# Attention, DFT and MLP on one core: orders of the copies behind the head loop and of batch 1's last cosine products

### What is the reference?

```python
def _moe_ref(x, w_ch1, w_ch2):            # x: 2 x 768 x 512, the attention's output
    X = np.fft.fft(x, axis=1)
    X = np.fft.fft(X, axis=2)
    mixed = np.real(X).astype(np.float32)
    u = x + mixed
    mu = np.mean(u, axis=-1, keepdims=True)
    var = np.mean((u - mu) ** 2, axis=-1, keepdims=True)
    un = (u - mu) / np.sqrt(var + 1e-06)
    ch = np.maximum(un @ w_ch1, 0.0) @ w_ch2
    return (u + ch).astype(np.float32)
```

### What does the change do?

It moves four calls in the programs of ScalarE and VectorE and one in TensorE's; no instruction is added or removed. On ScalarE the high part of the fourth half transform is copied ahead of batch 1's last even and odd parts, and batch 1's edge row behind the fifth. On VectorE the low part of the third comes ahead of the last folds, and that of the fifth ahead of the odd low part. On TensorE the cosine products of batch 1's third tile pair stand between the transposes of the third and the fourth normalized row tile.

```diff
@@ ScalarE, behind the head loop
+            half_high(0, 3)
             high_even_last()
             high_odd_last()
-            half_high(0, 3)
-            high_edge(1)
...
             half_high(0, 4)
+            high_edge(1)
             high(0)
             high(1)
             sine_part(0, 0)
@@ TensorE, batch 1
             sine_part(1, 0)
             sine_part(1, 1)
             norm_transpose(2)
+            cosine_part(1, 2)
             norm_transpose(3)
-            cosine_part(1, 2)
             sine_part(1, 2)
             edge_row(1)
@@ VectorE, behind the head loop
             keep_edge(0)
+            half_low(0, 2)
             last_sum()
             last_even()
             last_difference()
             last_odd()
-            half_low(0, 2)
             fold_edge()
             half_low(0, 3)
             last_even_low()
+            half_low(0, 4)
             last_odd_low()
-            half_low(0, 4)
             edge_low()
```

### Where does the old version spend its time?

One profiled execution on the slowest core, in us unless ns is written; L12 is line 12 of the kernel. 1 busy time (PEld: TensorE's weight loads), 2 busy tenths in 40 slices (PEclk: granted clock), 3 DMA queues, 4 the chain that ended last, 5 costly groups with the idle time before them and its releaser, 6 DMA issues.

```text
span 712.8 us, 10752 instructions
## 1 busy us (share of the span) xinstructions
PE 701.6 (98%) x3730; PEld 604.6 (85%) x3730; DVE 405.8 (57%) x825; ACT 336.5 (47%) x680; POOL 325.8 (46%) x315
## 2 busy tenths in 40 slices
PE   7999999999999998999999999999999999999998
PEld 4999999999999887888888888888888888888887
DVE  6999999999999577242121221212424566845443
ACT  5999999999999463232111111111232534222111
POOL 6788888899989687453000000110044545211100
PEclk9999999999999999999999999999999999999999
DMA  6566445435341224130000001010012120000002
GB/s 184 136 172 174 118 129 147 110 100 152 95 123 32 60 60 117 56 88 21 1 1 0 1 1 44 33 49 1 1 44 89 45 67 16 1 29 16 16 30 88
DMA packets 41352, 47.18 MB, mean 66 GB/s; under 512 B 16118, under 2 KB 29268, under 8 KB 41300
## 3 DMA queue, kind: packets, MB, share of 16 engines
q1 hardware_dynamic: 37860, 42.37, 20.7%
q0 software_dynamic: 3296, 4.09, 2.5%
q10 hardware_dynamic: 144, 0.05, 0.0%
HBM read 29.23 MB, written 3.15 MB: 45 GB/s over the span
## 4 chain that ended last, share of the span: by engine, by line
PE 91%; POOL 3%; DVE 3%; issue 2%; DMA 0%; ACT 0%; POOLq 0%; DVEq 0%; ACTq 0%
PE PS L1079 21%; PE PS L1081 20%; PE PS L1080 20%; PE PS L1172 8%; PE PS L1224 4%; PE PS L1223 4%; PE PS L1242 4%; PE PS L1243 4%; PE PS L1334 1%; PE PS L1190 1%; DVE X L1450 1%; PE PS L1259 1%; PE PS L1185 1%; POOL OS L647 1%; DMA const<-in_projb_dram 0%
## 5 line engine op out<-in xcount | busy, mean ns | idle before, releaser
L1628 DVE SCALAR_TENSOR_TENSOR HL<-PS,HH 128x512 fp32r<-128x512 f32 x48 | 33.1, 690 | 157.3 <-ACT HH L1065 157.3
L1065 ACT ACTIVATE HH<-PS 128x512 fp32r<-128x512 f32 x48 | 28.7, 598 | 186.8 <-PE PS L1081 186.8
L954 ACT ACTIVATE E<-PS,bias,factor 128x768 f32<-128x768 f32 x96 | 95.5, 995 | 10.5 <-DVE factor L1476 6.0
L1482 DVE TENSOR_TENSOR ETL<-PS,ETH 128x384 fp32r<-128x384 f32 x192 | 97.2, 548 | 0.2 <-ACT ETH L941 0.2
L1473 DVE TENSOR_REDUCE negmax<-PS 128x1 f32<-128x768 f32 x96 | 90.8, 946 | 8.6 <-PE PS L1224 8.5
L941 ACT ACTIVATE ETH<-PS 128x384 fp32r<-128x384 f32 x192 | 84.1, 493 | 0.9 <-PE PS L1172 0.5
L1172 PE MATMUL PS<-ident,E 128*128 128x128 f32 x576 | 79.8, 273 | 0.5 <-DVE ETL L1482 0.3
L1079 PE MATMUL PS<-W2H,HH 128*128 128x512 f32 x192 | 75.4, 393 | 1.9 <-DVE HL L1628 1.9
L1079 PE MATMUL PS<-UTH,W 128*128 128x512 f32 x192 | 75.7, 394 | 0.0
L1081 PE MATMUL PS<-W2H,HL 128*128 128x512 f32 x192 | 75.4, 393 | 0.0
L1080 PE MATMUL PS<-W2L,HH 128*128 128x512 f32 x192 | 75.3, 392 | 0.0
(11 more groups left out here) (216 smaller groups left out, 1535.9 us busy)
## 6 DMA issues: line engine op xcount, KB each, us to landing
RAW<-in_moe_w_ch_dram SPq DMA_DIRECT2D x32, 256.0 KB, 2.8
QK<-in_qk_dram SPq DMA_DIRECT2D x16, 384.0 KB, 4.1
VR<-in_v_dram SPq DMA_DIRECT2D x16, 192.0 KB, 2.7
QM<-TOPH SPq DMA_DIRECT2D x15, 192.0 KB, 2.8
KM<-TOPL SPq DMA_DIRECT2D x15, 192.0 KB, 3.1
TOPL<-QM SPq DMA_DIRECT2D x15, 192.0 KB, 3.2
TOPH<-TOPH SPq DMA_DIRECT2D x15, 192.0 KB, 3.4
out_dram<-fin SPq DMA_DIRECT2D x11, 256.0 KB, 2.0
```

Source lines behind the costliest of these rows:

```text
L954: nc.scalar.activation(E[:, tile % NE, :], s_bank(tile)[:, 0:S], ACT.Exp, bias=bias[:, t:t + 1], scale=factor[:, t:t + 1], accum_out=esum[ ...
L1482: nc.vector.tensor_tensor(ETL[where], blocks(ring(unit_no[kind, h, t])[:, 0:HC]), ETH[where].bitcast(F32), ALU.subtract).then_inc(emptied[ ...
```

### How fast was the old version?

| | |
|---|---|
| median of 3 runs | 711.29 us |
| the profiled execution's own time, its span | 714.56 us, 712.8 us |
| PE busy, share of the span | 701.6 us, 98% |
| DVE, ACT, POOL busy | 405.8, 336.5, 325.8 us |
| granted TensorE clock, mean | 0.998 |
| PE waited 240 to 270 us: for ACT OS, DVE THL, DVE UTL | 1.0, 0.4, 0.4 us |
| granted clock 270 to 279, 279 to 283, 283 to 287 us | 1.00, 0.57, 1.00 |

### Did it help?

The edit hardly moved the run time (-0.23%).

After the change the median is 710.27 us (708.87 to 711.13, 15 runs) against 711.71 us for the kernel before, measured beside it (710.42 to 715.08, 15 runs). The ratio is 0.9977, with a 95% interval of 0.9969 to 0.9986: about 1.6 us, or 0.23%, faster (the two medians differ by 1.44 us). The profiled executions differ by three times as much, 708.1 against 712.8 us of span, and most of that isn't the change's, as the first experiment shows.

The account below looks back on a forecast made before the run. TensorE was taken to bound the stretch; the first gap's 0.7 us counted, most of the second saving did not: 711.29 - 0.7 = 710.6 us, range 708.9 to 711.7.

Parts of the forecast that it names:

- First gap: TensorE's waits at batch 0's first cosine and sine products, for two low parts; sooner copies were to save 0.7 us.
- Second gap: TensorE's 0.35 us idle before the fourth row's transposes; seven cosine products fill it, TensorE about 1.15 us sooner in all.
- second saving: About 0.45 us from filling idle time before the fourth row's transposes; most was to be lost waiting for HL in the MLP.
- The reading of the long update: At VectorE's first update of X, 6.69 us against 0.67 later: VectorE is held off while GpSimd works.
- way to faster: VectorE slips into a break of GpSimd's weight splits, the wait and slow stretch go: 707 us possible.
- strongest way to slower: At TensorE's longer wait for HL: more time at the low clock, nine further slow matmuls, 1.8 us, giving 712.4 us.

Follow-up runs that it names:

- the first experiment: The kernel before, run again with no edit: 711.72 us median of 12, ratio 1.0003 (95% interval 0.9992 to 1.0013).

### Why was the prediction mostly right in its time, and wrong in one step?

The main cause of the measured outcome: two gaps of TensorE closed, 0.91 and 0.42 us, and what they gave was kept to the end. In the first gap TensorE waited for the low parts of batch 0's third and fifth half transforms; the new order of ScalarE's and VectorE's copies closes it. In the second it waited for the low part (UTL) that frees the bank of batch 1's fourth row transposes; the cosine products put ahead of these transposes close it.

The table gives us from the head loop's last transposes, one profiled execution each, for the kernel before, for each half of the change by itself, for the kernel before with GpSimd made to wait for VectorE's first two updates of X, and for the whole change. The second column is the start of the MLP's first product, the third that of ScalarE's copy of the first MLP result. In none of these executions was VectorE's first update of X held off behind GpSimd (below: the hold), as it was for 6.69 us in the first profile of before:

| kernel | MLP's first product | copy of its first result | end | saved at that copy, at the end |
|---|---|---|---|---|
| before, profiled again | 28.08 | 31.04 | 470.97 | |
| new order of the copies alone | 27.16 | 30.13 | 470.05 | 0.91, 0.92 |
| cosine products moved alone | 27.57 | 30.62 | 470.57 | 0.42, 0.40 |
| before, GpSimd made to wait | 28.07 | 31.04 | 470.96 | 0.00, 0.01 |
| both, the change | 26.67 | 29.71 | 469.59 | 1.33, 1.38 |

The two parts add up: 0.91 + 0.42 = 1.33 us at the copy, where both together give 1.33. From there on, nothing of it is lost. The trace's 1.38 us at the end agrees with the medians' 1.44 us and lies in the interval of the ratio 0.9977 (0.9969 to 0.9986, which is 1.0 to 2.2 us).

The forecast was 710.6 us with a range of 708.9 to 711.7, and 710.27 was measured. It gave a change within 0.2% a chance of 0.76 and faster by more than that only 0.17; the measured 0.23% is just on the faster side, and the interval covers both. Part of the nearness is luck. The forecast took off 0.7 us, about half of what was measured, from 711.29 us, the median of three runs, where fifteen runs beside the result gave 711.71: a saving 0.7 us too small and a start 0.4 us too low offset each other in part.

- **First gap, right in mechanism, too small in size.** The step was that TensorE waits for the low parts of batch 0's third and fifth half transforms, and that sooner copies give 0.7 us. The forecast let the first sine products start 0.7 us sooner, since it put the end of the fifth low part near 244.95 us. It ended at 245.22 in an execution that stood 0.51 us later at the head loop's end, so at 244.71 on the scale of before, and the sines waited for nothing: 0.82 us sooner. TensorE also restarted after each gap with wider spacing between its first matmuls (0.20 instead of 0.12 us at the sines); that went too, and 0.91 us was measured with the new order of the copies alone.
- **Second gap, right.** The step was that the cosine products fill TensorE's idle time ahead of the fourth row's transposes and bring it 0.45 us sooner to the MLP; with them moved alone, it was 0.51 us sooner at the MLP's first product and 0.42 us at the copy of its first result.
- **The step that failed: that most of the second saving does not survive.** The forecast took the profile's 6.69 us update of X, and TensorE's 1.94 us wait for HL (the low part of the MLP's hidden rows, which VectorE computes behind the update), as part of every execution, and so let GpSimd's run of weight splits set the time from there. The runs showed that the second saving is kept: with the cosine products moved alone TensorE had no wait for HL, and 0.40 of the 0.42 us stood at the end. The kernel before, run again, had neither the long update nor the wait: the update took 1.62 us, and the MLP to the end 3.87 us less. With GpSimd made to wait until the first two updates were done, so that the hold can't occur, the time was that of before (ratio 0.9995, 0.9986 to 1.0003). The hint stood in the numbers of before: the profiled execution took 714.56 us and the median was 711.29, a difference of 3.3 us, about what this one wait and the slow matmuls behind it cost. The forecast set a cost that the median doesn't hold against a median. For the same reason its way to faster (VectorE slips in between the splits, the wait goes, 707 us) brought nothing: VectorE did slip in in the profile of the change, but so it does in the kernel before's usual execution.
- **The reading of the long update, borne out in part.** VectorE was held off while GpSimd worked. The Trainium skill, "SBUF — State Buffer", section "Who interferes with whom", states that a VectorE instruction with two SBUF inputs contends with a GpSimd instruction that reads SBUF. This case's traces agree: an update of X takes 0.68 us next to an idle GpSimd and up to 1.78 beside weight splits. The Trainium skill, "SBUF — State Buffer", section "Summary: rules for kernel authors", says that the second to issue blocks until the first finishes. The 6.69 us update, issued at 270.25 us, 0.17 us into one split, stood through that one and four more, so here the measurement goes further than that sentence, and decides.
- **What the forecast said of an execution with the hold was wrong as well.** It expected 0.7 us of gain there. With VectorE made to wait ahead of its first update for GpSimd's fourteenth split, which stands in for the hold, the change made the kernel 1.34 us slower (476.28 against 474.94 us, one execution each). GpSimd's next weight split, released sooner, fell on VectorE's edge row (1.47 instead of 0.41 us), TensorE waited 3.63 instead of 2.06 us, and the granted clock was still 0.54 from 283 to 285 us, where without the change it was back at 1.00 from 283.3 us on. Of the 1.34 us only 0.19 stood there when TensorE restarted; the rest came with the longer stretch at the low clock. That is the strongest way to slower that the forecast named (it put 712.4 us, 1.1 above the median of before); it was seen with the forced hold, and in no profile without it.

Left open: what decides whether an update is passed over once or five times. In the execution with the 6.69 us update it was issued 0.17 us after a split began, in the other one of the same kernel some 0.2 us after. In the two profiles with the cosine products moved it was issued about 1.0 us after a split began and took 0.82 and 0.85 us. Open too is whether the change makes the hold rarer: 5 of 62 executions of before took 713.9 us or more and none of 15 after, which chance alone would give about three times in ten, and that those five had the hold isn't shown.

### What carries over to other kernels?

Before a wait of the profile enters the sum, compare the profiled execution's own time with the median: where it is longer by as much as that wait costs, the median may not hold the wait at all. Where a run's start scatters more than the change is worth, measure each profile from the last common instruction ahead of the change: on that scale savings of 0.91 and 0.42 us added up to the 1.33 of both, while times of 12 runs left each uncertain by about 0.8 us. And an engine that arrives sooner releases others sooner: look at what these then fall on.

### What did the runs show of the hardware?

- A VectorE operation of 0.68 us with two SBUF inputs stood 6.69 us beside an unbroken run of GpSimd operations of 1.3 us each; in other executions of the same kernel the two engines took turns, at some 1.7 us each.
- It went the other way too. Right behind that stretch, in the same profile, a GpSimd split of 1.3 us took 3.00 us, while the first four of VectorE's operations beside it, two of them updates of X, ran back to back at 0.67 us each:

```profile
278.36 3.00 POOL L750 TENSOR_TENSOR W<-RAW,W 128x512 fp32r<-128x512 f32 x1 [1.98 <-ACT W L921]
278.95 0.67 DVE L1450 TENSOR_TENSOR X<-X,DS 128x514 f32<-128x514 f32 x1
...
279.55 0.67 DVE L1451 TENSOR_TENSOR X<-X,DS 128x510 f32<-128x510 f32 x1
```

- The granted clock fell from full speed (2.4 GHz) to 0.50 (1.2 GHz) around waits of TensorE of 1.9 to 3.6 us. With the waits of 1.94 and 2.06 us it fell about half a microsecond after TensorE had restarted (0.95 and 1.00 in the first half microsecond, 0.50 in the next); with the wait of 3.63 us it fell while TensorE still waited, about 0.9 us ahead of the restart. In before's first profile matmuls were then 0.43 us apart instead of 0.23. With the 2.06 us wait the clock was back by 283.3 us, 4.0 us after TensorE restarted; with the 3.63 us wait it was still 0.54 from 283 to 285 us, 4 to 6 us after the restart.
